# Two blocks that end without GpSimd's drain, and a last tile that is gated and sent in four pieces

## The chip, the cores and the metric

The kernel runs on one core of a Trainium2 chip. A core has five engines that run on their own and meet by semaphores: TensorE (PE, matrix products), VectorE (DVE), ScalarE (ACT), GpSimd (POOL) and SyncE (SP). The metric is the device time of one execution in microseconds, and lower is better. It is a little more than the span that the profile shows, which runs from the kernel's first to its last instruction.

## What is computed

A long convolution over two sequences of 11456 positions by 128 channels, multiplied with its input, and behind it two layers of routed experts over the 22912 rows. Cut to what matters here, the second layer is:

```python
def _moe2_ref(x, expert_emb, tau, w1, w2):
    xn = x / (np.linalg.norm(x, axis=-1, keepdims=True) + 1e-06)
    en = expert_emb / (np.linalg.norm(expert_emb, axis=-1, keepdims=True) + 1e-06)
    logits = xn @ en.T / tau
    expert_idx = np.argmax(logits, axis=1)
    ...
    gate_w = probs[np.arange(N), expert_idx]
    for e in range(E):
        mask = expert_idx == e
        h = np.maximum(x[mask] @ w1[e], 0.0)
        out[mask] = gate_w[mask, None] * (h @ w2[e])
```

There are 8 experts, 128 channels and 1024 hidden units. The first layer has the same form with other logits.

## The kernel before

The program is two blocks, made in `build` (L2256 on). In a block each engine has its own function, and at the block's end all five meet at a barrier. The first block holds the convolution and the routing of the first layer. The second holds both expert layers: `routed_experts` (the first layer, which also routes for the second) and `last_experts` (the second, whose rows go to the output). Each `nc.Block()` ends like this, as the built program has it: TensorE, ScalarE, VectorE and SyncE each do a drain that reports to a semaphore, GpSimd does a drain of its own, then waits for the four reports and releases the others, which wait for that. A drain waits until the engine's earlier work is done. The rows of the barrier of the first block carry L2263, those of the second block L2259, and those of the program's start L2318.

Rows are sorted by expert and worked off in tiles of T = 512 rows, that is TA = 4 pieces of 128 rows, one piece for each set of 128 partitions. The tiles of one expert are a section: `sections` (L1372) writes the code for each of the 8 sections out one by one, each with a branch and a loop over its tiles; the bounds are read at run time from a plan. So the last tile has no section of its own to run in: what is left of it stands behind the sections. In a pass of the loop in `last_experts`, TensorE does the products of tile g, and beside them the results of the tile before are finished:

- ScalarE copies the sum `po` to `oT` (L2106).
- TensorE turns `oT` back to rows in four transposes into `pback` (`send_back`, L2020), in which `pgroups` is a view with four groups of 128 columns.
- VectorE in `rows` (L2155 to L2159) writes the four columns of row numbers `idx` (`tensor_copy`, shown as CAST), and multiplies all four groups by their gates in one operation of 128x512 into `o`, which then counts `o_done` up.
- GpSimd in its `body` (L2242 to L2244) waits for `o_done` in a semaphore instruction that also counts `issued` up, and then `send` (L2228 to L2233) issues four scatters, one for each piece of 128 rows: an indirect DMA that writes each row of `o` to the place in the output that `idx` names.

In the loops this finishing lies beside the products of the next tile. Behind the last section the same is done once more for the last tile: `rows(total(dve, plan))` on VectorE (L2220) and `body(g, ...)` on GpSimd (L2249). Then GpSimd calls `first.landed()` (L1873 to L1875), which waits for the last gathers and scatters of the first layer, waits for all scatters of its own (L2252), and goes to the barrier.

At the start of its part of this layer GpSimd fills `idx` and `o` itself (L2225, L2226) and sends a first tile that goes nowhere, whose first scatter waits for these fills.

Of the kernel before, what the change touches and what calls it, by code (L numbers as in the profile page):

```python
# [12 lines left out]
U32 = mybir.dt.uint32  # L13
ALU = mybir.AluOpType
# [32 lines left out]
TA = T // 128  # L47
# [1319 lines left out]
def limit(eng, plan, s):  # L1367

    return eng.value_load(plan[0:1, ENDS + s:ENDS + s + 1], min_val=0, max_val=MAXT)


def sections(eng, ends, enter, body):  # L1372

    for s in range(NE):
        with eng.If(ends[s] < ends[s + 1]):
            if enter:
                enter(s, s % 2, ends[s], ends[s + 1])
            if body:
                with eng.Fori(ends[s], ends[s + 1]) as g:
                    body(g, s % 2, s, ends[s])  # L1380


def total(eng, plan):

    return eng.value_load(plan[0:1, ENDS + NE:ENDS + NE + 1], min_val=N // T, max_val=MAXT)
# [496 lines left out]
def last_experts(ctx, nc, io, k, work, block, first, src, dst):  # L1882
# [4 lines left out]
    plan = k.plans[1]  # L1887
    assert (N - T) // NE >= 5 * T

    def sb(n, shape, dt=F32):  # L1890
        return ctx.enter_context(nc.sbuf_tensor(f"moe2_{n}", shape, dt))

    def sem(n):
        return ctx.enter_context(nc.semaphore(f"moe2_{n}"))

    x = sb("x", [128, TA, ROW])
    o = sb("o", [128, TA, D])
    meta_a = sb("meta_a", [128, TA, 2])
    meta_b = sb("meta_b", [128, TA, 2])
    idx = sb("idx", [128, TA], I32)  # L1900
    pgroups = pback[:, :, 0:2 * D].rearrange("p b (a n) -> p b a n", a=TA // 2)
# [17 lines left out]
    back_done = sem("back_done")  # L1919
# [3 lines left out]
    sent = sem("sent")  # L1923
    chain = sem("chain")
    padded = sem("padded")
    led_sent = sem("led_sent")
    all_sent = sem("all_sent")

# [187 lines left out]
    def _(dve):  # L2116
# [36 lines left out]
        def rows(g):  # L2153

            dve.wait_ge(back_done, g + 1)  # L2155
            dve.wait_ge(sent, g * (16 * TA))
            nc.vector.tensor_copy(idx[:], meta_b[:, :, 0]).then_inc(placed, 1)
            gates = meta_b[:, :, 1].rearrange("p (b a) -> p b a", b=2).unsqueeze(3)
            nc.vector.tensor_tensor(out=o[:].rearrange("p (b a) d -> p b a d", b=2), in0=pgroups,  # L2159
                                    in1=gates.to_broadcast([128, 2, TA // 2, D]), op=ALU.mult).then_inc(o_done, 1)  # L2160
# [56 lines left out]
            carry(g, Chain(dve, chain, g))  # L2217

        sections(dve, ends, None, body)
        rows(total(dve, plan))  # L2220

    @block.gpsimd
    def _(pool):
        last_row = pool.to_reg(N - 1)
        nc.gpsimd.memset(idx[:], BIG).then_inc(zeroed, 1)  # L2225
        nc.gpsimd.memset(o[:], 0.0).then_inc(zeroed, 1)  # L2226

        def send():  # L2228

            for a in range(TA):  # L2230
                pool.indirect_dma_start(dst, bass.IndirectOffsetOnAxis(ap=idx[:, a:a + 1].bitcast(U32), axis=0),  # L2231
                                        o[:, a, :], None, bounds_check=last_row, oob_is_err=False
                                        ).then_inc(sent, 16)  # L2233

        pool.wait_ge(zeroed, 2)
        send()
        pool.wait_ge(o_done, 3)
        send()
        pool.wait_ge(first.planned, 1)

        def body(g, q, s, start):
            pool.wait_ge(o_done, g + 2)  # L2242
            pool.sem_inc(issued, 1)
            send()  # L2244

        ends = [limit(pool, plan, s) for s in range(NE + 1)]
        sections(pool, ends, None, body)
        g = total(pool, plan)
        body(g, None, None, None)  # L2249
        first.landed()  # L2250
        pool.wait_ge(sent, g * (16 * TA) + 16 * TA)
        pool.sem_inc(issued, 1)  # L2252


def build(nc, io, out):

    att = nc.dram_tensor("attention", [1 + NB * 128, PITCH], F32).ap()
    rows = nc.dram_tensor("rows", [HEIGHT, ROW], F32).ap()
    with ExitStack() as ctx:  # L2259
        spec = ctx.enter_context(nc.sbuf_tensor("SPEC", [128, NU * 2 * F4], F32))  # L2260
        space = Space(spec)
        k = Constants(space)
        with ExitStack() as early:  # L2263
            block = early.enter_context(nc.Block())
            tables = Tables(early, nc, space)
            fft = attention(nc, io, att, early, block, spec, tables, k)
            first_routing(nc, io, k, att, early, block, space, tables, fft)
        work = Work(ctx, nc)
        block = ctx.enter_context(nc.Block())
        first = routed_experts(ctx, nc, io, k, work, block, att, rows)  # L2270
        last_experts(ctx, nc, io, k, work, block, first, rows, out)

# [53 lines left out]
```

## Time and profile before

| | us |
|---|---|
| three runs: lowest, median, highest | 1935.7, 1938.44, 1938.77 |
| the profiled execution, whole | 1939.1 |
| its span, first to last instruction | 1937.3 |
| TensorE's matrix products busy | 1835.5 (95% of the span) |
| VectorE busy | 1473.1 (76%) |
| ScalarE busy | 1183.2 (61%) |
| GpSimd busy | 905.3 (47%) |

In the rows below, times count from the span's start. In the timeline a row is: start, duration, engine, line, operation, output and input, then in brackets the engine's idle time before it and what ended it ("issue": nothing that the profile shows). Rows of one line of code give durations in ns as shortest, median and longest, and the first and last start. A small q behind an engine's name is its instruction queue: drains, waits and the like, which don't count as busy.

### The profile page before, as it was taken

The page shows a single profiled execution, that of the slowest core. Times are in us where ns is not written, and L with a number is a line of the kernel's source. Part 1 is how long each engine was busy: PE and PEld are TensorE (multiplying, and loading weights), DVE is VectorE, ACT ScalarE, POOL GpSimd, SP SyncE. Part 2 cuts the span into 40 slices and gives each one's busy share as a digit, 9 for nine tenths or more (in the row PEclk, how much of TensorE's full clock was granted, in tenths as well). Part 3 has the DMA queues.
Part 4 walks back from the last instruction along what each step waited for, and adds up shares of the span by engine and source line. Part 5 has one row for each costly group of instructions (what it writes and reads, how often), then busy time and mean ns, then how long its engine had stood idle before and what let it go on. Part 6 is the DMA issues. An engine that isn't in the chain of part 4 may idle for free.

```text
span 1937.3 us, 36600 instructions
## 1 busy us (share of the span) xinstructions
PE 1835.5 (95%) x10045; PEld 1460.6 (75%) x10045; DVE 1473.1 (76%) x3245; ACT 1183.2 (61%) x2454; POOL 905.3 (47%) x876
## 2 busy tenths in 40 slices
PE   8999999999988569999999999997999999999996
PEld 5777767767668557888888888875788888888885
DVE  4757999999983787776777777676677777777775
ACT  1785555555533246777777777775566666666664
POOL 1446545555420007777777777775233333333333
PEclk9999999999989799999999999998999999999998
DMA  2003455555569401111111111134311121121221
GB/s 90 1 4 92 107 124 121 126 120 126 124 134 222 61 30 57 48 48 45 47 48 49 46 47 46 46 67 87 76 44 45 45 64 45 41 87 44 89 62 50
DMA packets 233387, 138.29 MB, mean 71 GB/s; under 512 B 142168, under 2 KB 221090, under 8 KB 233170
## 3 DMA queue, kind: packets, MB, share of 16 engines
q1 hardware_dynamic: 209474, 96.51, 21.5%
q0 software_dynamic: 21952, 39.76, 7.5%
q10 hardware_dynamic: 1872, 0.93, 0.2%
q8 instruction: 45, 0.74, 0.2%
q14 instruction: 44, 0.36, 0.1%
HBM read 96.17 MB, written 43.09 MB: 72 GB/s over the span
## 4 chain that ended last, share of the span: by engine, by line
PE 55%; issue 2%; POOL 2%; DVE 1%; DMA 1%; ACT 0%; POOLq 0%; DVEq 0%; SPq 0%; ACTq 0%
PE moe_po L1390 8%; PE moe_po L1394 8%; PE moe_ph L1390 8%; PE moe_ph L1394 8%; PE moe_po L1391 8%; PE moe_ph L1391 8%; PE moe_pback L1545 2%; PE moe_px L1998 1%; PE moe_pback L2020 1%; PE moe_px L1522 1%; POOL rows L1821 1%; POOL moe_x L1828 1%; DMA moe_x<-attention,moe_at 0%; DMA out<-moe_o,moe_idx 0%; POOL out L2231 0%
## 5 line engine op out<-in xcount | busy, mean ns | idle before, releaser
L2231 POOL DMA_INDIRECT out<-moe_o,moe_idx x196 | 191.7, 978 | 384.5 <-DVE moe_o L2159 336.1
L2149 DVE SCALAR_TENSOR_TENSOR moe_h_lo<-moe_ph,moe_h_hi 128x512 fp32r<-128x512 f32 x384 | 260.1, 689 | 119.4 <-ACT moe_h_hi L2083 112.0
L1390 PE MATMUL moe_ph<-moe_x_hi,moe_w_hi 128*128 128x512 f32 x760 | 308.2, 405 | 2.9 <-DVE moe_w_lo L1703 0.9
L1390 PE MATMUL moe_po<-moe_h_hi,moe_w_hi 128*128 128x512 f32 x760 | 305.9, 403 | 0.0
L1394 PE MATMUL moe_po<-moe_h_lo,moe_w_hi 128*128 128x512 f32 x760 | 298.4, 393 | 4.4 <-DVE moe_h_lo L2149 3.2
L1394 PE MATMUL moe_ph<-moe_x_lo,moe_w_hi 128*128 128x512 f32 x760 | 299.0, 393 | 0.3 <-DVE moe_x_lo L1709 0.3
L2083 ACT ACTIVATE moe_h_hi<-moe_ph 128x512 fp32r<-128x512 f32 x384 | 229.6, 598 | 113.7 <-PE moe_ph L1394 105.5
L1391 PE MATMUL moe_ph<-moe_x_hi,moe_w_lo 128*128 128x512 f32 x760 | 297.9, 392 | 0.0
L1391 PE MATMUL moe_po<-moe_h_hi,moe_w_lo 128*128 128x512 f32 x760 | 296.8, 391 | 0.0
L1720 DVE SCALAR_TENSOR_TENSOR moe_h_lo<-moe_ph,moe_h_hi 128x512 fp32r<-128x512 f32 x376 | 257.1, 689 | 34.4 <-ACT moe_h_hi L1616 28.5
L1616 ACT ACTIVATE moe_h_hi<-moe_ph 128x512 fp32r<-128x512 f32 x376 | 225.1, 604 | 80.9 <-PE moe_ph L1394 66.7
L1821 POOL DMA_INDIRECT rows<-moe_out,moe_r_idx x196 | 199.0, 1015 | 93.3 <-DVE moe_r_idx L773 47.5
L1828 POOL DMA_INDIRECT moe_x<-attention,moe_at x192 | 195.4, 1018 | 61.4 <-issue 58.0
L374 PEld LDWEIGHTS ps<-dft_rows_sb,W 107*119 107x119 f32 x1536 | 172.7, 187 | 19.9 <-issue 19.9
L374 PE MATMUL ps<-dft_rows_sb,W 107*119 107x108 f32 x1536 | 178.0, 270 | 6.7 <-DVE W L508 5.5
L1394 PEld LDWEIGHTS moe_po<-moe_h_lo,moe_w_hi 128*128 128x128 f32 x760 | 143.0, 188 | 39.2 <-DVE moe_h_lo L1720 4.6
L1390 PEld LDWEIGHTS moe_ph<-moe_x_hi,moe_w_hi 128*128 128x128 f32 x760 | 144.1, 190 | 32.2 <-issue 3.7
L1394 PEld LDWEIGHTS moe_ph<-moe_x_lo,moe_w_hi 128*128 128x128 f32 x760 | 143.6, 189 | 32.0 <-DVE moe_x_lo L1709 1.0
L1391 PEld LDWEIGHTS moe_po<-moe_h_hi,moe_w_lo 128*128 128x128 f32 x760 | 143.4, 189 | 27.8
L1391 PEld LDWEIGHTS moe_ph<-moe_x_hi,moe_w_lo 128*128 128x128 f32 x760 | 144.4, 190 | 26.4
L1390 PEld LDWEIGHTS moe_po<-moe_h_hi,moe_w_hi 128*128 128x128 f32 x760 | 143.0, 188 | 26.8
L387 PE MATMUL ps<-A,dft_cols_sb 119*109 119x432 f32 x384 | 155.4, 527 | 0.3 <-DVE POOLED L540 0.3
(233 smaller groups left out, 3277.8 us busy)
## 6 DMA issues: line engine op xcount, KB each, us to landing
moe_x<-rows SPq DMA_DIRECT2D x49, 260.0 KB, 2.9
X<-in_x SPq DMA_DIRECT2D x64, 192.5 KB, 5.3
V<-in_v SPq DMA_DIRECT2D x64, 192.5 KB, 4.2
XF<-in_xf SPq DMA_DIRECT2D x64, 192.5 KB, 2.5
moe_w_raw<-in_moe_w SPq DMA_DIRECT2D x24, 512.0 KB, 3.7
SPEC<-attention SPq DMA_DIRECT2D x23, 512.0 KB, 6.9
attention<-POOLED SPq DMA_DIRECT2D x48, 220.0 KB
rows<-moe_out,moe_r_idx POOLq DMA_INDIRECT x196
```

The costliest lines, as they stand in the source:

```text
L374: mm = nc.tensor.matmul(p[0:KW, a, c * 2 * H1:(c + 1) * 2 * H1], W[g % 2][0:N1, a, c, 0:KW], dft_rows[0:N1, :], start=True, stop=True)
L387: mm = nc.tensor.matmul(p[0:N2, x, 0:F4], dft_cols[0:KW, x * N2:(x + 1) * N2], A[g % 2][0:KW, :, :, x, :].rearrange("p a c f -> p (a c) f" ...
L1390: nc.tensor.matmul(o, hi, m_hi, start=start, stop=False)
L1391: nc.tensor.matmul(o, lo, m_hi, start=False, stop=False)
L1394: return nc.tensor.matmul(o, hi, m_lo, start=False, stop=stop)
L1616: nc.scalar.activation(h_hi[c][:], ph[c % 4][:], ACT.Relu).then_inc(hhi_done, 1)
L1720: nc.vector.scalar_tensor_tensor(out=h_lo[c][:], in0=ph[c % 4][:], scalar=0.0, in1=h_hi[c][:].bitcast(F32), op0=ALU.max, op1=ALU.subtract) ...
L1821: pool.indirect_dma_start(dst, bass.IndirectOffsetOnAxis(ap=idx[:, a:a + 1].bitcast(U32), axis=0), out[:, a, 0:ROW], None, bounds_check=la ...
L1828: pool.indirect_dma_start(x[:, a, :], None, src, bass.IndirectOffsetOnAxis(ap=index[:, a:a + 1].bitcast(U32), axis=0), bounds_check=NB * 1 ...
L2083: nc.scalar.activation(h_hi[c][:], ph[c % 4][:], ACT.Relu).then_inc(hhi_done, 1)
L2149: nc.vector.scalar_tensor_tensor(out=h_lo[c][:], in0=ph[c % 4][:], scalar=0.0, in1=h_hi[c][:].bitcast(F32), op0=ALU.max, op1=ALU.subtract) ...
L2231: pool.indirect_dma_start(dst, bass.IndirectOffsetOnAxis(ap=idx[:, a:a + 1].bitcast(U32), axis=0), o[:, a, :], None, bounds_check=last_row ...
```

## The change

Both blocks are made with `no_gpsimd_drain=True`. In the built program GpSimd's drain at the two barriers is gone. Each of the other four engines now does a drain that reports nothing, followed by a semaphore instruction that reports; its wait for the release stays as it was. The drain at the program's start stays.

The last tile's finishing is written out. VectorE multiplies each piece of 128 rows by its gate in an operation of its own, and each counts a new semaphore `ended` up. GpSimd first does `first.landed()`, and then for each piece waits for `ended` and sends it.

```diff
+    ended = sem("ended")
...
         sections(dve, ends, None, body)
-        rows(total(dve, plan))
+        g = total(dve, plan)
+        dve.wait_ge(back_done, g + 1)
+        dve.wait_ge(sent, g * (16 * TA))
+        nc.vector.tensor_copy(idx[:], meta_b[:, :, 0])
+        for a in range(TA):
+            nc.vector.tensor_scalar(o[:, a, :], pgroups[:, a // 2, a % 2, :], meta_b[:, a, 1:2], None, ALU.mult
+                                    ).then_inc(ended, 1)
...
+        def send_piece(a):
+
+            pool.indirect_dma_start(dst, bass.IndirectOffsetOnAxis(ap=idx[:, a:a + 1].bitcast(U32), axis=0),
+                                    o[:, a, :], None, bounds_check=last_row, oob_is_err=False
+                                    ).then_inc(sent, 16)
+
         def send():
 
             for a in range(TA):
-                pool.indirect_dma_start(dst, bass.IndirectOffsetOnAxis(ap=idx[:, a:a + 1].bitcast(U32), axis=0),
-                                        o[:, a, :], None, bounds_check=last_row, oob_is_err=False
-                                        ).then_inc(sent, 16)
+                send_piece(a)
...
         sections(pool, ends, None, body)
         g = total(pool, plan)
-        body(g, None, None, None)
         first.landed()
+        for a in range(TA):
+            pool.wait_ge(ended, a + 1)
+            send_piece(a)
         pool.wait_ge(sent, g * (16 * TA) + 16 * TA)
         pool.sem_inc(issued, 1)
...
-            block = early.enter_context(nc.Block())
+            block = early.enter_context(nc.Block(no_gpsimd_drain=True))
...
-        block = ctx.enter_context(nc.Block())
+        block = ctx.enter_context(nc.Block(no_gpsimd_drain=True))
```

The order of instructions on GpSimd behind the last section, before. A wait in brackets stands on the row named, or on an instruction that only waits ahead of it; drains and semaphore instructions have no rows of their own.

```order
L1375 UNCONDITIONAL_BRANCH
L1385 TENSOR_LOAD SPEC
L1385 ISA x2
L2242 REGISTER_ALU
L2231 DMA out<-moe_o,moe_idx 22912x128 [waits moe2_o_done]
L2231 DMA out<-moe_o,moe_idx 22912x128 x3
L1873 ISA
L2251 ISA [waits moe_x_in,moe_sent]
L2259 UNCONDITIONAL_BRANCH [waits moe2_sent]
```

And in the changed kernel:

```order
L1375 UNCONDITIONAL_BRANCH
L1385 TENSOR_LOAD SPEC
L1385 ISA x2
L1873 ISA
L2237 DMA out<-moe_o,moe_idx 22912x128 [waits moe_x_in,moe_sent,moe2_ended]
L2237 DMA out<-moe_o,moe_idx 22912x128 [waits moe2_ended] x3
L2264 ISA
L2272 UNCONDITIONAL_BRANCH [waits moe2_sent]
```

The wait for the first layer's transfers moved ahead of the scatters. The wait for VectorE, which stood in a semaphore instruction ahead of the four, is now one on each of the four scatters.

VectorE at the same place, before:

```order
L1385 TENSOR_LOAD SPEC
L1385 ISA x2
L2155 REGISTER_ALU
L2156 REGISTER_ALU [waits moe2_back_done]
L2157 CAST moe_idx<-moe_meta_b 128x4 [waits moe2_sent]
L2159 TENSOR_TENSOR moe_o<-moe_pback,moe_meta_b 128x512
L2259 UNCONDITIONAL_BRANCH
```

And in the changed kernel:

```order
L1385 TENSOR_LOAD SPEC
L1385 ISA x2
L2222 REGISTER_ALU
L2223 REGISTER_ALU [waits moe2_back_done]
L2224 CAST moe_idx<-moe_meta_b 128x4 [waits moe2_sent]
L2226 TENSOR_SCALAR moe_o<-moe_pback,moe_meta_b 128x128 x4
L2272 UNCONDITIONAL_BRANCH
```

The one multiplication of 512 columns became four of 128; what stands ahead of it is the same.

## Rows read from the trace of the kernel before

**Rows 1.** The page: the span and the chain that ended last.

```profile
span 1937.3 us, 36600 instructions
...
PE 55%; issue 2%; POOL 2%; DVE 1%; DMA 1%; ACT 0%; POOLq 0%; DVEq 0%; SPq 0%; ACTq 0%
```

**Rows 2.** Timeline of all engines, 1921 to 1929: the last tile.

```profile
1921.12 0.60 ACT L2106 ACTIVATE moe_oT<-moe_po 128x512 f32<-128x512 f32 x1 [1.73 <-PE moe_po L1394]
...
1921.77 0.66 PE L2020 MATMUL moe_pback<-SPEC,moe_oT 128*128 128x128 f32 x4 [0.77 <-ACT moe_oT L2106]
1922.56 0.17 DVE L2157 CAST moe_idx<-moe_meta_b 128x4 int32<-128x4 f32 x1 [1.36 <-PE moe_pback L2020]
1922.64 0.68 DVE L2159 TENSOR_TENSOR moe_o<-moe_pback,moe_meta_b 128x512 f32<-128x512 f32 x1
1924.14 0.97 POOL L2231 DMA_INDIRECT out<-moe_o,moe_idx  x1 [5.96 <-DVE moe_o L2159]
1925.42 0.98 POOL L2231 DMA_INDIRECT out<-moe_o,moe_idx  x1 [0.30 <-issue]
...
1927.98 0.98 POOL L2231 DMA_INDIRECT out<-moe_o,moe_idx  x1 [0.30 <-issue]
```

**Rows 3.** Line 2252, GpSimd's wait for the landing of all scatters.

```profile
L2252 POOLq EVENT_SEMAPHORE  x1: 17/17/17, 1930.1 to 1930.1; - x1
```

**Rows 4.** Line 2259, the barrier at the end of the second block.

```profile
L2259 POOLq EVENT_SEMAPHORE  x2: 17/17/17, 1937.1 to 1937.2; - x2
...
L2259 PEldq DRAIN  x1: 702/702/702, 1921.8 to 1921.8; - x1
L2259 DVEq DRAIN  x1: 739/739/739, 1922.6 to 1922.6; - x1
L2259 POOLq DRAIN  x1: 6853/6853/6853, 1930.2 to 1930.2; - x1
```

**Rows 5.** Line 2263, the barrier at the end of the first block.

```profile
L2263 POOLq DRAIN  x1: 5097/5097/5097, 558.8 to 558.8; - x1
...
L2263 DVEq DRAIN  x1: 17/17/17, 715.9 to 715.9; - x1
...
L2263 DVEq EVENT_SEMAPHORE  x1: 21/21/21, 716.1 to 716.1; - x1
...
  DVE moe_half L1678: 0.6, 1
```

**Rows 6.** Timeline of GpSimd, 555 to 720.

```profile
558.80 5.01 POOL L1342 MEMSET SPEC<- 128x5888 f32 x1
```

**Rows 7.** Line 1697, VectorE's multiplication of 128x128 by a factor per row.

```profile
L1697 DVE TENSOR_SCALAR moe_emb<-moe_emb,moe_emb_ss x1: 287/287/287, 725.0 to 725.0; 128x128 f32<-128x128 f32 x1
```

**Rows 8.** The chain in order of time, 1920 on: start, duration, what.

```profile
1923.35 0.02 POOLq L2243
1923.37 0.77 issue
1924.14 0.97 POOL out L2231
```

**Rows 9.** Timeline of GpSimd, 1350 to 1358: a scatter that waits by itself.

```profile
1352.18 0.55 POOL L2226 MEMSET moe_o<- 128x512 f32 x1
1353.01 0.97 POOL L2231 DMA_INDIRECT out<-moe_o,moe_idx  x1 [0.28 <-POOL moe_o L2226]
```

**Rows 10.** Line 2318, the barrier at the program's start.

```profile
L2318 POOLq DRAIN  x1: 187/187/187, 0.3 to 0.3; - x1
```

**Rows 11.** Timeline of GpSimd, 1686 to 1697: inside one tile's scatters.

```profile
1692.47 0.97 POOL L2231 DMA_INDIRECT out<-moe_o,moe_idx  x1 [3.09 <-issue]
```

**Rows 12.** Busy time in windows: window, its length, then busy us by engine.

```profile
1374.00:1490.00 116.00, 116.00 (x548) 95.72 (x547) 89.40 (x166) 77.62 (x137) 37.37 (x39) 1.00 0.18 53
```

**Rows 13.** The output's scatters, all of the program.

```profile
L2231 POOL DMA_INDIRECT out<-moe_o,moe_idx x196: 970/976/1345, 1353.0 to 1928.0; - x196
```

## The prediction

> **What bounds the kernel now.** Start with the chain that ended last [rows 1]. TensorE has 55% of it and no other engine over 2%: almost all of the span is matrix products, and the change touches none of them. So I read only two places, the end of the span and the barrier between the two blocks. At the end the timeline [rows 2] shows a serial tail: ScalarE copies the last product out (1921.12), TensorE turns it back (1921.77), VectorE writes the indices (1922.56) and multiplies by the gates (1922.64, 0.68 us, so done at 1923.32), and GpSimd issues four scatters from 1924.14, one every 1.28 us (0.98 us busy and 0.30 us of issue), the last at 1927.98. GpSimd's last wait, for the landing of the fourth scatter, ends at 1930.1 [rows 3]. The span ends at 1937.3. The reader should stop at that difference of 7.2 us: the chain ends with the last scatter and doesn't name it, because a drain counts as no work. The barrier's own line does [rows 4]: GpSimd's DRAIN starts at 1930.2 and takes 6.85 us, while the drains of TensorE and VectorE start at 1921.8 and 1922.6 and take 0.70 and 0.74 us. Everyone else has been waiting for GpSimd for about 14 us.
>
> **The change, part by part.**
>
> *The last block's drain.* With it gone, GpSimd goes from its last wait to the barrier's semaphores. What remains behind the wait is what stands around the drain now: 1930.2 less 1930.1 before it, and 1937.3 less 1937.05 (1930.2 + 6.85) behind it, about 0.3 us in all. **Term: -6.85 us**, none of it beside other work in the span. Nothing else is late there: the four other engines reach the barrier before 1924. The risk is that the work behind the drain doesn't vanish but waits for whoever asks next; that is the first rival.
>
> *The first block's drain.* Its 5.10 us [rows 5] began at 558.8, and a memset of 5.01 us ran over the same stretch [rows 6]. The barrier opened only after VectorE's drain at 715.9, and VectorE's first instruction behind it waited 0.6 us [rows 5]. So GpSimd had been ready for 152 us: the removal is worth nothing. What the new form adds is one instruction on each of the four other engines: the built program has a plain drain and then a semaphore instruction that reports, where before the drain itself reported. On VectorE, the last to come, such an instruction takes 21 ns [rows 5], with its issue about 0.05 us. Bounds 0 and 0.2 us (four times that, if they did not overlap). I take **+0.05 us**. At the last barrier the same addition is hidden behind GpSimd's scatters, which outlast the others by over 6 us; if that cover were gone it would cost the same 0.05.
>
> *The last tile in four pieces.* One operation of 128x512 becomes four of 128x128. The nearest row is a VectorE multiply of 128x128 by a per-row factor, 287 ns [rows 7]; it reads SBUF and not PSUM. The other bound is a quarter of today's operation, 0.68 / 4 = 0.17 us [rows 2], if no part of an operation were fixed. I take 0.29, the row of the same shape. The first piece is then ready at 1922.64 + 0.29 = 1922.93 and not at 1923.32: **-0.39 us** (-0.51 at the other bound). The fourth is ready later than the whole was, at the latest at 1922.64 + 4 x 0.29 = 1923.80, but its scatter isn't due before 1923.21 + 3 x 1.28 = 1927.05, so three sends hide that. Without that cover it would cost 0.48.
>
> *Where the wait stands.* Now a semaphore instruction waits for the whole tile and then the scatter is issued: the chain shows the wait over at 1923.37, then 0.77 us of issue [rows 8]. In the changed kernel the wait is on the scatter itself (the order above shows it on each of the four), and the waits of the closing step of the first expert stage come ahead of it; those were met when that stage's last scatters had landed, before the second stage's tiles began. One row shows a scatter that waits by itself with GpSimd otherwise ready: behind the memset that ended at 1352.73 it starts at 1353.01, 0.28 us after its release [rows 9]. By that row the first scatter starts at 1922.93 + 0.28 = 1923.21, not 1924.14; by the row of today it would be 1922.93 + 0.82 = 1923.75 (0.82 is 1924.14 less 1923.32). The ends are thus -0.54 and 0 for this part. I take **-0.54 us**, since the form of the instruction is the same as in the row at 1353.01; against it stands that there the releaser was GpSimd itself.
>
> *Three more waits between the scatters.* Pieces 2 to 4 each have their own. All are ready at 1923.80 at the latest, the second scatter is due at 1923.21 + 1.28 = 1924.49. If the instruction can be prepared ahead, as at 1353.01, the pace stays 1.28 and they cost nothing. If each is prepared only when its wait is met and the one before has gone, each gap is 0.82 instead of 0.30: +1.56 us. I take 0 and keep 1.56 for the range.
>
> **Sum**: -6.85 + 0.05 - 0.39 - 0.54 = **-7.73 us**. The span would end at 1929.5 or 1929.6 instead of 1937.3, and the profiled execution of 1939.1 (1.8 us of it outside the span) would take 1931.4. The median of the three runs is 1938.44, 0.66 below the profiled one, so the forecast is 1938.44 - 7.73 = **1930.7 us**.
>
> **Rivals.**
>
> *The drain's work only moves.* The 1.8 us outside the span are runtime work on the same engines. The trace has three drains on GpSimd: 0.19 us at the start [rows 10], 5.10 us which is the memset in front of it, and 6.85 us with nothing recorded in front of it, all four scatters having landed. Only the last comes behind scatters, so what it does belongs to them in some way the trace doesn't show. If whatever the runtime does on GpSimd after the span has to do that same work when the kernel hasn't, the 6.85 us come back in the 1.8 us outside, and the gain is only that of the pieces: 1938.44 - 0.93 + 0.05 = 1937.6 us, no measurable change. The span in the profile would still be near 1929.6. For it: an unexplained wait that begins after all landings is hardly a wait for data. Against it: the drain stands in the span now, and those 1.8 us contain no trace of a second one. The Trainium skill (VectorE: DVE Perf Modes, The DRAIN you can't avoid) says that the code that the runtime puts around a kernel has drains of its own on all five engines, each about 12 ns. If that holds here, there is a drain on GpSimd behind ours that costs nothing today because ours came first, and by that rule this rival is the likelier; no row of this trace lies outside the span to decide it.
>
> *The pieces lose their pace.* All three gaps at 0.82: -6.85 + 0.05 - 0.39 + 1.56 and no gain from the wait's place gives -5.63, 1932.8 us. The steady 0.30 us between scatters is of instructions without a wait, so it isn't evidence against.
>
> *Slower: the code behind the first block moves.* One more instruction per engine there shifts every later instruction of TensorE, ScalarE, VectorE and SyncE, and one fewer on GpSimd, so that a loop over tiles may lie differently in what the engine has at hand. The price of one such stall is bounded by a gap in GpSimd's queue in the middle of a tile: 3.09 us of issue between two scatters that are otherwise 0.30 apart [rows 11], 2.8 us over the usual. It is free there, as TensorE is busy 116.00 of 116 us [rows 12]. On TensorE each would count in full. To be slower by over 0.2% it must eat 7.73 + 3.9 = 11.6 us, five such stalls; at one in each of the 16 sections of the two expert stages it would be 16 x 2.8 - 7.7 = 37 us slower, 1975. Against it: the last stage's scatters run from 1353.0 to 1928.0 [rows 13], 72 us to each of its eight sections on average, so that stretch of 116 us should hold a change of section, and TensorE shows no idle time in it. This is the only mechanism I see that ends above the time before.
>
> **How the numbers follow.** A measurement of this kernel tells about 0.2% (3.9 us) from no change: its three runs lie between 1935.7 and 1938.77. I give the forecast 0.60, the pieces without pace 0.06, the moved drain 0.30 and the moved code 0.04. The likeliest case's own range is 1928.2 to 1933: 1930.7 less 2.5 (the lowest run is 2.7 below the median), and above it the lost pace (1932.8). The range has to hold 8 in 10, and that case with its neighbour holds only 0.66, so it reaches over the moved drain: 1937.6, or 1938.1 if the wait's place gives nothing either. That makes 1928.2 to 1938.3. Faster by over 0.2% is 0.66, within 0.2% 0.30, slower 0.04.
>
> **What would show it.** In the changed kernel's profile: no GpSimd drain on the barriers' lines; a last wait near 1929.2 and a span of 1929.6; the difference between execution and span, 1.8 us now, which at 8 to 9 us would prove the first rival; four VectorE operations of 128x128 near 0.29 us with the first scatter about 0.3 us behind the first of them (0.8 us if I'm wrong on the wait's place); scatters 1.28 us apart (1.8 us in the second rival); VectorE's wait of 0.6 us at the first barrier, at most 0.2 longer; and TensorE without idle time in the tiles of the last stage. What makes the prediction wrong is above all the first of these: a span that falls and a time that doesn't.

## The result, and the profile after

| | before | changed |
|---|---|---|
| median of 6 runs, us | 1938.51 | 1930.43 |
| lowest and highest, us | 1935.52, 1940.19 | 1928.94, 1932.44 |
| profiled execution, us | 1939.1 | 1931.26 |
| its span, us | 1937.3 | 1929.5 |
| outside the span, us | 1.8 | 1.8 |

The ratio is 0.9962 with an interval of 0.9949 to 0.9975: 7.4 us faster by the ratio (the interval reaches from 4.8 to 9.9), 8.1 us by the two medians. The forecast was 1930.7.

The first reading is the end of the span. The head of the page, and then the timeline of VectorE and GpSimd from 1922.5 on, to be held against [rows 2] (start, duration, engine, line, operation, then the idle time ahead of it and who ended it):

```profile
span 1929.5 us, 36607 instructions
```

```profile
1922.51 0.17 DVE L2224 CAST moe_idx<-moe_meta_b 128x4 int32<-128x4 f32 x1 [1.36 <-PE moe_pback L2021]
1922.58 1.12 DVE L2226 TENSOR_SCALAR moe_o<-moe_pback,moe_meta_b 128x128 f32<-128x128 f32 x4
1923.20 0.98 POOL L2237 DMA_INDIRECT out<-moe_o,moe_idx  x1 [5.07 <-DVE moe_o L2226]
...
1927.04 0.98 POOL L2237 DMA_INDIRECT out<-moe_o,moe_idx  x1 [0.30 <-issue]
```

The indices are written at 1922.51, within 0.05 us of where they stood before (1922.56), so the two tails can be compared by their own clocks. The first scatter starts at 1923.20 where it started at 1924.14, and the fourth at 1927.04, three times 1.28 us later, so the pace has not changed. The chain of waits, in order of time, shows where that comes from, against [rows 8]:

```profile
1922.67 0.25 DVE moe_o L2226
1922.93 0.27 DVEq L2272
...
1923.20 0.58 POOL out L2237
```

The first piece is ready at 1922.93 and GpSimd's scatter is running 0.27 us later; the 0.77 us of issue that stood behind the wait is not there. Two lines of code follow: GpSimd's last wait, against [rows 3], and the four gated pieces.

```profile
L2265 POOLq EVENT_SEMAPHORE  x1: 17/17/17, 1929.2 to 1929.2; - x1
```

```profile
L2226 DVE TENSOR_SCALAR moe_o<-moe_pback,moe_meta_b x4: 339/340/344, 1922.6 to 1923.4; 128x128 f32<-128x128 f32 x4
```

The barrier at the end of the second block, against [rows 4]:

```profile
L2272 DVEq EVENT_SEMAPHORE  x2: 21/21/21, 1923.8 to 1929.4; - x2
L2272 POOLq EVENT_SEMAPHORE  x2: 17/17/17, 1929.3 to 1929.4; - x2
...
L2272 DVEq DRAIN  x1: 1076/1076/1076, 1922.7 to 1922.7; - x1
```

There is no row of a drain on GpSimd any more. It is at its semaphores 0.1 us behind the last wait, and the span ends 0.3 us behind that wait. VectorE's drain is longer than its 739 ns before, since four pieces stand ahead of it, and ends at 1923.8, over 5 us before anybody asks.

The barrier between the blocks, against [rows 5], and VectorE's first instruction behind it in the timeline. Before, that view gave the same instruction a wait of 0.58 us:

```profile
L2276 DVEq EVENT_SEMAPHORE  x2: 21/21/21, 716.1 to 716.3; - x2
...
L2276 DVEq DRAIN  x1: 17/17/17, 716.0 to 716.0; - x1
...
  DVE moe_half L1678: 0.6, 1
```

```profile
716.42 0.06 DVE L1678 MEMSET moe_half<- 128x4 f32 x1 [0.65 <-PEq L2276]
```

VectorE has one semaphore row more there, and waits 0.65 instead of 0.58 us. The kernels below show the same two values: 0.65 where the drain is left out (e1, e4), 0.58 where it is kept (e2, e10). And the window over the last stage, of which [rows 12] showed the first 116 us: TensorE is busy for the whole 546.00 us, as it is before in the same window.

```profile
1374.00:1920.00 546.00, 546.00 (x2582) 450.98 (x2581) 425.39 (x783) 366.49 (x645) 180.28 (x184) 1.00 0.20 59
```

### The profile page after: what moved, and what is told of

Read it like the earlier page. It is cut to its first block, busy times and chain, and to the rows that moved or that the text cites. A ratio compares the mean times of both kernels' runs of the same rounds, so it can differ in the third digit from the quotient of the medians.

```text
span 1929.5 us, 36607 instructions
## 1 busy us (share of the span) xinstructions
PE 1835.1 (95%) x10045; PEld 1460.9 (76%) x10045; DVE 1477.3 (77%) x3248; ACT 1183.8 (61%) x2454; POOL 906.5 (47%) x876
## 4 chain that ended last, share of the span: by engine, by line
PE 55%; issue 3%; POOL 2%; DVE 1%; DMA 1%; ACT 1%; POOLq 0%; DVEq 0%; SPq 0%; ACTq 0%
PE moe_po L1390 8%; PE moe_ph L1390 8%; PE moe_po L1394 8%; PE moe_ph L1394 8%; PE moe_ph L1391 8%; PE moe_po L1391 8%; PE moe_pback L1545 2%; PE moe_px L1999 1%; PE moe_pback L2021 1%; PE moe_px L1522 1%; POOL rows L1821 1%; POOL moe_x L1828 1%; DMA moe_x<-attention,moe_at 0%; DMA out<-moe_o,moe_idx 0%; POOL out L2237 0%
```

## The experiments

One difficulty runs through all of them: the time at which the last tile's indices are written differs by several microseconds between profiled executions, whatever the edit (1922.56 before, and from 1918.13 to 1924.35 in the runs below). So a single execution's total says nothing on an edit of a microsecond. What can be compared is the tail by itself, from the writing of the indices to the end of the span, in one profiled execution of each kernel. This table collects the tails:

| kernel | indices written | span's end | tail | against 14.7 |
|---|---|---|---|---|
| before | 1922.56 | 1937.3 | 14.7 | |
| the change | 1922.51 | 1929.5 | 7.0 | -7.7 |
| e1: no drains only | 1921.56 | 1929.4 | 7.8 | -6.9 |
| e2: pieces only | 1923.05 | 1936.9 | 13.9 | -0.9 |
| e3: wait on the scatter, one operation, no drain | 1918.13 | 1925.4 | 7.3 | -7.5 |
| e4: pieces, a semaphore instruction ahead, no drain | 1920.21 | 1927.7 | 7.5 | -7.2 |
| e10: drains in the passes too | 1920.71 | 1929.0 | 8.3 | -6.5 |

### The parts of the change

**The drains alone.** In each of the first four recorded expectations theory A is what the prediction says, and theory B is the rival to it. The kernel here is the one before, without the two drains:

```
-            block = early.enter_context(nc.Block())
+            block = early.enter_context(nc.Block(no_gpsimd_drain=True))
...
-        block = ctx.enter_context(nc.Block())
+        block = ctx.enter_context(nc.Block(no_gpsimd_drain=True))
```

> The kernel before with the drains on GpSimd taken out of both blocks' ends, and nothing else. Theory A (the drain is a cost of its own that nobody pays later): the span ends 6.85 us earlier, at about 1930.5, the time outside the span stays 1.8 us, and the median falls by 6.8 us (ratio 0.9965). Theory B (the drain's work moves to the runtime's code behind the span): the span falls the same, the time doesn't, and about 8.6 us lie outside the span.

Measured: median 1931.2 us (5 runs) against 1938.39 (15), ratio 0.9963 (0.995 to 0.9977). The profiled execution, 1931.2 us, has a span of 1929.4 us, so again 1.8 us outside. Its timeline and its last wait:

```profile
1921.63 0.68 DVE L2159 TENSOR_TENSOR moe_o<-moe_pback,moe_meta_b 128x512 f32<-128x512 f32 x1
1923.14 0.97 POOL L2231 DMA_INDIRECT out<-moe_o,moe_idx  x1 [5.96 <-DVE moe_o L2159]
...
1926.97 0.98 POOL L2231 DMA_INDIRECT out<-moe_o,moe_idx  x1 [0.30 <-issue]
```

```profile
L2252 POOLq EVENT_SEMAPHORE  x1: 17/17/17, 1929.1 to 1929.1; - x1
```

The scatter starts 0.83 us behind the product, as before, and the tail is 6.9 us shorter. The drain's work did not move behind the span: 1.8 us lie outside it with the drain and without, so the first rival falls.

**The pieces alone**, that is, the changed kernel with both drains back.

```
-            block = early.enter_context(nc.Block(no_gpsimd_drain=True))
+            block = early.enter_context(nc.Block())
...
-        block = ctx.enter_context(nc.Block(no_gpsimd_drain=True))
+        block = ctx.enter_context(nc.Block())
```

> The changed kernel with both drains put back: only the last tile in four pieces. Theory A (the two parts add up): the first scatter starts about 0.93 us earlier against VectorE's index write than before (0.62 to 0.69 us behind it and not 1.58), GpSimd's last drain still takes 6.8 to 6.9 us, and the median falls by 0.9 us, which can't be told from none. Theory B (the drain is a fixed deadline counted from something earlier than the last landing): the drain becomes longer by 0.9 us, 7.8, and the span doesn't fall.

Measured: median 1935.87 us (11 runs) against 1938.39, ratio 0.9988 (0.9979 to 0.9997), or 2.3 us with an interval of 0.6 to 4.1. The expected 0.9 lies in that interval, but such totals are too wide to show it. The tail shows it:

```profile
1923.05 0.17 DVE L2224 CAST moe_idx<-moe_meta_b 128x4 int32<-128x4 f32 x1 [1.36 <-PE moe_pback L2021]
...
1923.75 0.97 POOL L2237 DMA_INDIRECT out<-moe_o,moe_idx  x1 [5.07 <-DVE moe_o L2226]
```

```profile
L2272 POOLq DRAIN  x1: 6853/6853/6853, 1929.8 to 1929.8; - x1
```

The first scatter starts 0.70 us behind the writing of the indices, where before it was 1.58, and the drain is back with the same 6853 ns. The tail is 0.9 us shorter here and 6.9 us shorter in the run above, together 7.8 us. The whole change gave 7.7, and the table resolves 0.1 us, so the two parts add up.

**The two halves of the 0.9 us.** Both kernels are the changed one with an edit. First, the gates are applied in one wide operation again, and each scatter still holds its wait, now for the same count:

```
-        for a in range(TA):
-            nc.vector.tensor_scalar(o[:, a, :], pgroups[:, a // 2, a % 2, :], meta_b[:, a, 1:2], None, ALU.mult
-                                    ).then_inc(ended, 1)
+        gates = meta_b[:, :, 1].rearrange("p (b a) -> p b a", b=2).unsqueeze(3)
+        nc.vector.tensor_tensor(out=o[:].rearrange("p (b a) d -> p b a d", b=2), in0=pgroups,
+                                in1=gates.to_broadcast([128, 2, TA // 2, D]), op=ALU.mult).then_inc(ended, 1)
...
-            pool.wait_ge(ended, a + 1)
+            pool.wait_ge(ended, 1)
```

> The changed kernel with the last tile multiplied in one operation of 128x512 again, and each scatter waiting for that. Theory A (the wait on the scatter itself is worth 0.54 us by itself): the first scatter starts 0.28 us behind the end of the operation, not 0.82. Theory B (the gain of the start came from the pieces alone, or the 0.28 needs an earlier release): it starts 0.82 us behind.

Then the pieces, with each wait on a semaphore instruction ahead of the scatter:

```
             pool.wait_ge(ended, a + 1)
+            pool.sem_inc(issued, 1)
             send_piece(a)
```

> The changed kernel with each piece's wait moved from the scatter into a semaphore instruction ahead of it (it also counts a semaphore up that nobody reads). Theory A: the first scatter starts about 0.8 us behind the end of the first piece, and since pieces 2 to 4 are long ready, the semaphore instructions run ahead of the scatters, so the pace stays 1.28 us. Theory B (a wait between two scatters costs the preparation of the next): starts are 1.8 us apart and the last scatter starts 1.6 us later.

Measured: 1927.24 and 1929.5 us, one execution each; both reached the last tile earlier than the kernel before, by 4.4 and 2.4 us, which is the spread named above. Their last tiles:

```profile
1918.21 0.69 DVE L2226 TENSOR_TENSOR moe_o<-moe_pback,moe_meta_b 128x512 f32<-128x512 f32 x1
1919.17 0.98 POOL L2237 DMA_INDIRECT out<-moe_o,moe_idx  x1 [5.40 <-DVE moe_o L2226]
```

```profile
1920.29 1.12 DVE L2226 TENSOR_SCALAR moe_o<-moe_pback,moe_meta_b 128x128 f32<-128x128 f32 x4
1921.45 0.98 POOL L2237 DMA_INDIRECT out<-moe_o,moe_idx  x1 [5.60 <-DVE moe_o L2226]
1922.73 0.98 POOL L2237 DMA_INDIRECT out<-moe_o,moe_idx  x1 [0.30 <-issue]
```

In the first the product ends at 1918.90 and the scatter starts 0.27 us later. In the second the first piece ends at 1920.63 (1920.29 and the 0.34 of one piece) and the scatter starts 0.82 us later. So what decides is whether the scatter holds its wait itself: 0.55 us. The pieces give the rest. The pace of 1.28 us held even with a waiting instruction in between, so a wait that has already been met costs no pace here. Pieces two to four were all ready before their turn. What a wait would cost that is met only after its turn has come, these runs do not show.

### What the drain is

Nothing in the trace of before said why a drain takes 6.85 us when everything has landed. Three theories: A, a drain costs a fixed time; B, it grows with the DMAs that GpSimd issued since something was last cleared; C, it waits out a time after the last transfer. The next four kernels are the kernel before with one addition each, and all keep both drains at the blocks' ends.

A second drain right behind the first:

```
         pool.sem_inc(issued, 1)
+        pool.drain(fusable=False)
+        pool.sem_inc(issued, 1)
```

> The kernel before with a second drain on GpSimd directly ahead of the one of the last barrier (the first block's drain stays too). Theory A (each drain does fixed work once GpSimd has sent transfers in the program): both take 6.85 us, the span grows by 6.9. Theory B (it clears up after the transfers since the last drain, so much for each): the first takes 6.85, the second under 0.2. Theory C (it waits for something that ends a fixed time after the last transfer): the first takes 6.85, the second under 0.2, as in B.

Ten microseconds more between the last landing and the drain (14 copies on VectorE, one after the other, that GpSimd waits for):

```
+        dve.wait_ge(sent, g * (16 * TA) + 16 * TA)
+        for n in range(14):
+            nc.vector.tensor_copy(x_lo[:], px[:]).then_inc(later, 1)
+            dve.wait_ge(later, n + 1)
...
+        pool.wait_ge(later, 14)
+        pool.sem_inc(issued, 1)
```

> The kernel before with 14 chained copies of 128x512 on VectorE, about 10 us, that start when the last scatter has landed and that GpSimd waits for before the last barrier. Theories A and B: the drain still takes 6.85 us, and the span grows by about 10 us. Theory C: what it waits for has ended meanwhile, the drain takes under 0.2 us and the span grows by 3 to 4 us only.

A drain in the first expert stage, when the first four gathers have landed:

```
         gather_by(k.where[:, 0:TA])
+        pool.wait_ge(x_in, XN)
+        pool.sem_inc(issued, 1)
+        pool.drain(fusable=False)
+        pool.sem_inc(issued, 1)
```

> The kernel before with one more drain on GpSimd early in the second block, behind the landing of the program's first four gathers (at 717 to 723 us). Theory A: it takes 6.85 us like the last one, after 4 transfers as after 584. Theory B: under 0.5 us if the price is by the transfer (4 of 584, if the last drain's 6.85 are for all of them) . Theory C: 6.85 us. The stage behind it starts some us later, which says nothing on the theories.

A drain between the third and the fourth scatter of the last tile:

```
+        send(0, TA - 1)
+        pool.wait_ge(sent, g * (16 * TA) + 16 * (TA - 1))
+        pool.sem_inc(issued, 1)
+        pool.drain(fusable=False)
+        pool.sem_inc(issued, 1)
+        send(TA - 1, TA)
```

> The kernel before with one more drain on GpSimd between the third and the fourth scatter of the last tile, behind the landing of the third. Theories A and C: both drains take 6.85 us. Theory B: the first takes 6.85 us and the second, with a single transfer since, under 0.3 us.

Measured, each once, beside 1934.5 us for the kernel before: 1939.62, 1951.03, 1939.74 and 1940.05 us. Of these differences some 5 us are the spread named above. The tails, against 14.7 us before, are 14.8, 24.8, 14.8 and 16.5 us: a second drain and an early drain cost the tail nothing that can be seen, and the copies cost it their ten microseconds. The drains, one fence for each kernel, in that order:

```profile
L2253 POOLq DRAIN  x1: 6853/6853/6853, 1930.6 to 1930.6; - x1
...
L2261 POOLq DRAIN  x1: 40/40/40, 1937.5 to 1937.5; - x1
```

```profile
L2267 POOLq DRAIN  x1: 6853/6853/6853, 1942.1 to 1942.1; - x1
```

```profile
L1847 POOLq DRAIN  x1: 382/382/382, 723.4 to 723.4; - x1
...
L2263 POOLq DRAIN  x1: 6846/6846/6846, 1930.9 to 1930.9; - x1
```

```profile
L2254 POOLq DRAIN  x1: 6773/6773/6773, 1928.1 to 1928.1; - x1
...
L2266 POOLq DRAIN  x1: 132/132/132, 1937.9 to 1937.9; - x1
```

A falls by the first: a drain with nothing since the last takes 40 ns. C falls by the second: the copies put ten microseconds between the last landing and the drain, and it takes the same 6853 ns. B stands: 0.38 us after four DMAs, 0.13 after one, and one scatter fewer ahead of the large one makes it 80 ns shorter. But B as a plain sum can't be right either. 588 indirect DMAs stand ahead of the last drain, 80 ns each would be 47 us, and the early drain of the third kernel did not shorten the last one by its four. Something starts the count anew in between. From here on that is called clearing; what GpSimd does when it clears, no trace here shows. The next kernel measures when it happens.

**A ladder.** Behind the last tile, the kernel before drains, and then sends the last tile's scatters again, 8, 16, 40, 80, 100, 120 and 200 of them, with a drain ahead of each group; the barrier's drain follows the last. These rows are written again to where they already stand; it is work that the kernel before doesn't have.

```
+        for n in (8, 16, 40, 80, 100, 120, 200):
+            pool.drain(fusable=False)
+            pool.sem_inc(issued, 1)
+            for m in range(n // TA):
+                for a in range(TA):
+                    pool.indirect_dma_start(dst, bass.IndirectOffsetOnAxis(ap=idx[:, a:a + 1].bitcast(U32), axis=0),
+                                            o[:, a, :], None, bounds_check=last_row, oob_is_err=False
+                                            ).then_inc(again, 16)
+                more += 16 * TA
+                pool.wait_ge(again, more)
+                pool.sem_inc(issued, 1)
```

> The kernel before; at its end, behind the last landing, GpSimd does a drain, sends the last tile's scatters again (the same rows to the same places) until 8 more transfers are out, waits for their landing, drains, and so on with 16, 40, 80, 100, 120 and 200. The last of these is cleared by the barrier's own drain. What is known: 0, 1 and 4 transfers since the last drain cost 0.04, 0.13 and 0.38 us, 583 or more cost 6.77 to 6.85. Theory A (0.083 us for each up to a limit near 84, because GpSimd clears older ones while it sends): 0.7, 1.4, 3.4, 6.7 us for the first four, then 6.9 for 100, 120 and 200. Theory B (a saw: it clears them all at once each 112 transfers, where the trace shows a longer send): 0.7, 1.4, 3.4, 6.7, 8.4, then 0.7 for 120 and 7.3 for 200. Theory C (the price per transfer isn't constant): 6.9 is reached only by the large numbers, and 40 costs far less than 3.4.

Measured: 2929.7 us, span 2927.9. The drains in order of time, the first behind the kernel's own 588 DMAs, the others behind 8, 16, 40, 80, 100 and 120, and the barrier's behind 200:

```profile
L2256 POOLq DRAIN  x1: 6858/6858/6858, 1930.0 to 1930.0; - x1
L2256 POOLq DRAIN  x1: 701/701/701, 1950.5 to 1950.5; - x1
L2256 POOLq DRAIN  x1: 1344/1344/1344, 1978.4 to 1978.4; - x1
L2256 POOLq DRAIN  x1: 3304/3304/3304, 2047.7 to 2047.7; - x1
L2256 POOLq DRAIN  x1: 6571/6571/6571, 2186.7 to 2186.7; - x1
L2256 POOLq DRAIN  x1: 8204/8204/8204, 2362.9 to 2362.9; - x1
L2256 POOLq DRAIN  x1: 609/609/609, 2577.6 to 2577.6; - x1
...
L2272 POOLq DRAIN  x1: 7142/7142/7142, 2920.5 to 2920.5; - x1
```

This is theory B of the expectation, the saw. Up to 100 it is a straight line: 0.04 us and 0.0816 us for each DMA (8.164 / 100; 6.531 / 80 gives the same, and 0.661 / 8 is 0.0826). Behind 120 it takes only 0.61 us, as if 7 were left (0.04 + 7 x 0.0816 = 0.61), and behind 200 it takes 7.14, as if 87 were left (0.04 + 87 x 0.0816 = 7.14). Both say the same: 113 are gone. GpSimd's timeline in the group of 120 shows where; the gap stands between the 113th scatter behind the drain and the one after it, and in the group of 200 it stands at the same place:

```profile
2561.86 0.97 POOL L2260 DMA_INDIRECT out<-moe_o,moe_idx  x1 [1.97 <-DMA out<-moe_o,moe_idx]
2565.96 0.97 POOL L2260 DMA_INDIRECT out<-moe_o,moe_idx  x1 [3.13 <-issue]
2567.24 0.98 POOL L2260 DMA_INDIRECT out<-moe_o,moe_idx  x1 [0.30 <-issue]
```

So the cost is a saw: it rises by 0.08 us for each indirect DMA, up to a send at which GpSimd stops for 2.8 us (4.10 from start to start instead of 1.28) and begins anew. That gap is the one of [rows 11]: 4.07 us from start to start at 1692.47. In the kernel before it stands at the DMA with 505 others ahead of it, which leaves 588 - 505 = 83 for the end, 0.04 + 83 x 0.0816 = 6.81 us, and the barrier's drain took 6.85. (The places are counted in GpSimd's timeline, over all its indirect DMAs, 392 in the first expert layer and 196 in the second.)

**The other way out.** If that is so, the last drain can be kept and made short by draining earlier, while GpSimd has nothing to do:

```
         def body(g, q, s, start):
+            pool.drain(fusable=False)
             pool.wait_ge(o_done, g + 2)
```

> The kernel before with one more drain on GpSimd at the start of each tile's pass in the last stage, ahead of its wait for the tile, where it is idle for 7 us; the drains of both barriers stay. Theory A (the drain clears up after the transfers since the last one): a drain in a pass takes 0.3 to 0.5 us inside that idle time and delays nothing, the barrier's drain takes 0.4 and not 6.85 us, and the median falls by 6.4 us (ratio 0.9967). Theory B (drains in the loop hold the scatters up): the first scatter of each tile starts later than before, but GpSimd isn't on the chain, so the time falls just the same unless VectorE has to wait for a landing.

Measured: median 1930.05 us (7 runs) against 1936.93, ratio 0.9968 (0.9957 to 0.9979), span 1929.0. The barrier's drain and those in the passes:

```profile
L2260 POOLq DRAIN  x1: 375/375/375, 1928.4 to 1928.4; - x1
...
L2242 POOLq DRAIN  x47: 4240/4762/5302, 1371.3 to 1913.6; - x47
```

The same tile as in [rows 11], in GpSimd's timeline, has lost its gap:

```profile
1687.86 0.97 POOL L2231 DMA_INDIRECT out<-moe_o,moe_idx  x1 [0.30 <-issue]
1689.13 0.97 POOL L2231 DMA_INDIRECT out<-moe_o,moe_idx  x1 [0.30 <-issue]
1690.41 0.98 POOL L2231 DMA_INDIRECT out<-moe_o,moe_idx  x1 [0.30 <-issue]
```

The drains in the passes are ten times longer than the 0.3 to 0.5 us that were expected. They begin while the pass before is still sending: the last one starts at 1913.6, with two scatters still to come (at 1914.09 and 1915.38), and ends 4.24 us later, at 1917.8. An estimate from this case's rows gives the same end: the scatter of 1915.38 lands 2.1 us after its start, as the last one before did (1927.98 to 1930.1), and four DMAs cost 0.38 us more, together 1917.9. That a drain waits for landings is not tested further. The product of that pass is ready only at 1921.47, and its scatter starts 0.84 us behind it, as before, so the drain cost nothing there. This kernel keeps both drains and has nearly the whole gain of leaving them out: four DMAs are left at the end instead of 83, and its tail is 6.5 us shorter, as 6.85 - 0.375 asks.

**What the saw costs in the first expert stage.** There longer gaps stand at the DMAs with 113, 225 and 337 others ahead of them, at 899.68, 1076.48 and 1253.24. Busy time in windows, of the kernel before, around the first gap and behind it (TensorE is the first figure behind the length):

```profile
895.00:915.00 20.00, 19.43 (x100) 15.53 (x99) 12.59 (x39) 14.39 (x43) 13.32 (x14) 1.00 0.18 48
915.00:1070.00 155.00, 155.00 (x802) 128.89 (x801) 111.90 (x363) 113.92 (x322) 113.30 (x112) 1.00 0.17 47
```

TensorE loses 0.57 us in the window of the gap and is not idle at all in the 155 us behind it. It loses 0.54 and 0.62 us in those of the other two and nothing in the 150 us between those, and the changed kernel and e1 show the same within 0.04 us. In e7 the gaps come at gathers instead of scatters, and at the first two TensorE loses 0.00 and 0.03 us:

```profile
905.00:930.00 25.00, 25.00 (x130) 20.42 (x129) 17.67 (x59) 18.25 (x52) 18.15 (x18) 1.00 0.17 48
```

So the three gaps cost TensorE some 1.7 us, the engine that bounds the kernel. Behind e7's third gap TensorE waits 1.51 us for a gather, and whether that gap is the reason stays open, since e5 and e6, whose gaps stand as before, also wait for a gather once in that stretch (up to 1267.92 and 1281.32).

## Why the prediction was right, point by point

- **Last drain, -6.85.** e1 took the two drains away and nothing else, and its tail is 6.9 us shorter. That nothing else was late there held too: in the changed kernel all other engines are at the barrier by 1923.8.
- **First drain, 0 and +0.05 for the new instruction.** VectorE waits 0.65 instead of 0.58 us: +0.07, inside the bounds of 0 and 0.2. The reading that GpSimd had been ready for 152 us decides this term. No indirect DMA stood ahead of this drain, so by the ladder its 5.10 us were the memset of 5.01 us and nothing to clear. The two drains looked alike by their rows and had nothing in common.
- **First piece, -0.39.** This term was mis-sized. The nearest row, 287 ns from SBUF, stood for an operation that took 340 ns from PSUM, so the true term is 0.68 - 0.34 = -0.34. That the piece was ready at 1922.93 just as forecast is luck: two errors of 0.05 us cancelled, as this execution reached the tile that much earlier. The fourth was ready at 1923.70 (1922.58 and 1.12), since the pieces start 0.26 us apart.
- **The wait on the scatter, -0.54.** 0.27 us from release to start, with a piece and with the wide operation (e3), 0.82 with a semaphore instruction ahead (e4). The row at 1353.01 was the right one to take; that its releaser was GpSimd itself and not VectorE made no difference.
- **Three more waits, 0.** Scatters are 1.28 us apart in every one of these kernels. The forecast's condition, that each piece is ready before its scatter is due, held too; the price of 1.56 us for waits that are met late was not tested.
- **Rival 1, the drain's work only moves, was given 0.30 and fell.** 1.8 us lie outside the span with the drain and without, and e1's median falls with its span. The Trainium skill (VectorE: DVE Perf Modes, The DRAIN you can't avoid) has the runtime's own drains at about 12 ns; whether there is one on GpSimd behind ours no run here shows, but if there is, it did not take over what ours had done. The argument for the rival, that a wait that begins after all landings is hardly one for data, was correct and did not lead there: the time went to GpSimd itself, by the number of DMAs that it had issued, and without the drain it was not paid inside the measured time. The only row of before that hints at this is the gap of [rows 11].
- **Rival 3, the code moves.** It had no effect that can be seen: TensorE is busy 546.00 of 546 us in the last stage, and between 716.5 and 1331 us, most of the first, it is busy 597.43 us where it was 597.59. But its price came from a row that has another cause. The 3.09 us of [rows 11] were taken for GpSimd waiting for code; e9 shows the same gap at a fixed count behind a drain, and e10, which drains in each pass of that stage, has none there. So 2.8 us is no price of moved code, and for that this case has no row at all. It hurt little only because the rival had 0.04.

Sum by measured parts: -6.85 + 0.07 - 0.34 - 0.55 = -7.67 us, against -7.73 forecast, and 8.1 us between the two medians. The runs behind these medians spread over 3.5 and 4.7 us, so the totals bear out the sum but can't resolve its small terms; that the median came within 0.3 us of the forecast is partly luck.

Not settled:

- **Why the gap of the second stage stands where it does.** The three gaps of the first stage (3.23 us from start to start) move to 117, 229 and 341 with the early drain of e7, four later, as a count from the last drain asks. The next would be due at 449 and the one after at 561. At 449 there is a small gap, 1.82 us, in the kernel before, and in e7 it too stands four later, at 453. The full 4.07 stands at 505 in both. The first stage has 392 DMAs, and 505 is 113 more, which looks as if the second stage's scatters were counted by themselves from their start and the small gap cleared only what the first stage had left. That is a reading and no run tested it. The 83 of the arithmetic above rests on the gap's place at 505; the drain's own length gives the same number, (6.85 - 0.04) / 0.0816 = 83.5.
- **Why clearing 112 at once in the middle costs 2.8 us** when a drain would take 0.0816 x 112 = 9.1 us for as many.
- **What taking the three gaps of the first stage away would give.** TensorE loses 1.7 us around them, but no kernel drained in that stage in time to avoid them.

## What to carry to other kernels

In this kernel the block's own waits already cover every landing of GpSimd's indirect DMAs, and its end drain cost 0.08 us for each of them since the last clearing. The longest drain measured took 8.2 us, behind 100; behind 113 it would be 9.3 us, an estimate by the line of e9. Where another kernel has such waits, leave the drain out, or if it must stay, drain earlier in a place where GpSimd is idle. When one engine's result releases an indirect DMA on the critical path, put the wait on the DMA itself and nothing between them, which was worth 0.55 us here. Split the result so that the first part releases the first DMA, which was worth about 0.3 us. And read a drain's row by what stood ahead of it on its engine, not by its length: of two drains of 5 and 7 us, one covered a memset and was worth nothing. Last, a gap on an engine that is off the critical path can still reach the engine that bounds the kernel, as the three of the first stage do.

## What the hardware showed that was not expected

- A drain on GpSimd with no other work left ahead of it takes 0.04 us when no indirect DMA was issued since the last drain, and 0.0816 us more for each one (128 rows each) that was, up to 100 of them, though all have landed: 0.13 at one, 0.38 at four, 0.70 at eight, 8.20 at 100. Time passed makes no difference (6853 ns with and without ten microseconds in between).
- With 113 of them since a drain, the next send waits 2.8 us longer (4.10 us from start to start instead of 1.28), and a drain behind it finds only those sent since: 0.61 us after 120, 7.14 us after 200. In the first expert stage such gaps come again every 112 DMAs and take 0.5 to 0.6 us each from TensorE.
- An indirect DMA that holds its wait itself starts 0.27 us after its release; one that stands behind a waiting semaphore instruction starts 0.82 us after it.
